# Linear attention and two channel mixers on one core: products of tokens up to eight apart made by VectorE and GpSimd instead of four

**Profile.** How to read it: one execution, slowest core, us unless ns; L and a number is a source line. 1 busy time by engine, 2 the same in 40 slices (tenths; PEclk the granted TensorE clock), 3 DMA queues, 4 the chain that set the end, 5 groups by cost and what they waited for, 6 DMA issues and landing times.

```text
span 688.8 us, 20255 instructions
## 1 busy us (share of the span) xinstructions
PE 658.9 (96%) x8860; PEld 625.7 (91%) x8860; DVE 456.6 (66%) x729; ACT 285.4 (41%) x580; POOL 315.0 (46%) x262
## 2 busy tenths in 40 slices
PE   3898999699999999999999999999999999999998
PEld 2786799699999899999999899999999899999997
DVE  6987787877877875766776875666786541212654
ACT  2145634242467522222367532213367541112674
POOL 6573875763752452651763353461773220030522
PEclk9999999899999999999999999999999999999999
DMA  8422542611201120201201220300101010000010
GB/s 191 120 84 51 157 144 72 156 49 46 54 2 58 48 62 25 71 7 36 62 2 49 57 62 3 78 21 24 29 2 36 2 37 0 1 1 1 0 36 35
DMA packets 28169, 33.93 MB, mean 49 GB/s; under 512 B 9040, under 2 KB 21072, under 8 KB 28080
## 3 DMA queue, kind: packets, MB, share of 16 engines
q1 hardware_dynamic: 26864, 30.66, 16.6%
q10 hardware_dynamic: 1216, 1.97, 1.2%
HBM read 27.31 MB, written 4.72 MB: 46 GB/s over the span
## 4 chain that ended last, share of the span: by engine, by line
PE 82%; DVE 10%; issue 3%; ACT 2%; DMA 1%; POOL 1%; SPq 0%; DVEq 0%; ACTq 0%; POOLq 0%
PE acc L910 8%; PE acc L911 7%; PE acc L915 7%; PE hb L891 7%; PE hb L892 7%; PE hb L893 7%; PE att L759 5%; PE hb L930 4%; PE hb L932 4%; PE hb L931 4%; PE acc L950 4%; PE acc L958 4%; PE acc L951 4%; PE att L808 2%; DMA k_t<-in_kT_dram 1%
## 5 line engine op out<-in xcount | busy, mean ns | idle before, releaser
L1103 ACT ACTIVATE r_hi<-hb 128x386 fp32r<-128x386 f32 (+1 forms) x96 | 47.2, 492 | 225.2 <-PE hb L893 225.1
L1491 DVE SCALAR_TENSOR_TENSOR r_lo<-hb,r_hi 128x386 fp32r<-128x386 f32 (+1 forms) x96 | 52.6, 551 | 120.0 <-ACT r_hi L1103 120.0
L1649 POOL TENSOR_TENSOR r_lo<-conv,r_hi 128x384 fp32r<-128x384 f32 x64 | 65.1, 1018 | 133.3 <-ACT r_hi L1118 133.3
L1597 POOL TENSOR_TENSOR k_t<-k_t,blocks 112x512 f32<-112x512 f32 x60 | 80.6, 1344 | 68.5 <-PE att L759 59.2
L910 PE MATMUL acc<-r_hi,w_ch_hi 128*128 128x386 f32 (+1 forms) x288 | 102.3, 355 | 6.0 <-DVE x L1499 6.0
L1516 DVE SCALAR_TENSOR_TENSOR conv<-hb,convw,conv 128x384 f32<-128x384 f32 x128 | 78.9, 616 | 35.4 <-ACT conv L1135 32.6
L891 PE MATMUL hb<-u_hi,w_ch_hi 128*128 128x386 f32 (+1 forms) x288 | 97.9, 340 | 0.0
L911 PE MATMUL acc<-r_hi,w_ch_lo 128*128 128x386 f32 (+1 forms) x288 | 97.8, 340 | 0.0
L892 PE MATMUL hb<-u_hi,w_ch_lo 128*128 128x386 f32 (+1 forms) x288 | 97.6, 339 | 0.0
L893 PE MATMUL hb<-u_lo,w_ch_hi 128*128 128x386 f32 (+1 forms) x288 | 96.9, 337 | 0.0
L915 PE MATMUL acc<-r_lo,w_ch_hi 128*128 128x386 f32 (+1 forms) x288 | 66.6, 339 | 0.0
(11 more groups left out here) (186 smaller groups left out, 1322.0 us busy)
## 6 DMA issues: line engine op xcount, KB each, us to landing
v_p<-in_vn_dram SPq DMA_DIRECT2D x12, 384.0 KB, 3.5
out_dram<-ostage SPq DMA_DIRECT2D x23, 192.0 KB, 2.0
gates<-in_fT_dram SPq DMA_DIRECT2D x20, 192.0 KB, 3.5
q_t<-in_qT_dram SPq DMA_DIRECT2D x20, 192.0 KB, 3.7
k_t<-in_kT_dram SPq DMA_DIRECT2D x20, 192.0 KB, 3.5
ostage<-in_w_ch_dram SPq DMA_DIRECT2D x14, 192.0 KB, 3.0
conv<-in_w_ch_dram SPq DMA_DIRECT2D x10, 192.0 KB, 2.4
ostage<-in_w_out_dram SPq DMA_DIRECT2D x5, 192.0 KB, 2.6
```

What stands on the lines that cost most here:

```text
L1597: nc.gpsimd.tensor_tensor(view, view, gated_by, ALU.mult).then_inc(k_ready, 1)
```

**Old kernel.**

| what | value |
|---|---|
| median of 3 runs | 692.51 us (692.18 to 694.73) |
| profiled execution, its own time | 690.67 us |
| its span | 688.8 us |
| TensorE matmul busy | 658.9 us, 96% |
| VectorE busy | 456.6 us, 66% |
| ScalarE busy | 285.4 us, 41% |
| GpSimd busy | 315.0 us, 46% |
| chain that ended last | TensorE 82%, VectorE 10%, issue 3%, ScalarE 2% |
| mean granted clock | 0.994 |

**Reference program.**

```python
B, H, S, D = 4, 8, 768, 48
f = 1.0 / (1.0 + np.exp(-f_logit))
for t in range(S):
    state = f[:, :, t, :, None] * state + np.einsum('bhd,bhe->bhde', k[:, :, t], v[:, :, t])
    y[:, :, t] = np.einsum('bhd,bhde->bhe', q[:, :, t], state)
# y as x (B, 768, 384); U 768x32, V 32x768
u = x + (x.transpose(0, 2, 1) @ U @ V).transpose(0, 2, 1)
x = u + np.maximum(u @ w_ch1, 0.0) @ w_ch2            # 384 -> 1536 -> 384
h = np.maximum(x @ w_in, 0.0)                         # 384 -> 1024
conv = sum over k of conv_w[k] * h shifted by k - 1   # along the tokens
return (h / (1 + exp(-conv))) @ w_out                 # 1024 -> 384
```

**Patch.** The group within which scores are made off TensorE grows from four tokens to eight, so level 2 (blocks of four) of the nine near duos leaves TensorE. What was one round of elementwise products with half on each engine (level 1) is now: level 1 with two halves, and level 2 in two rounds of two halves, one half by VectorE (`second_half`) and one by GpSimd (`make_near`). The first of these two rounds and its sums form a task of its own, `fours`. The sum tile holds 64 pairs for a duo where it held 16; the spread takes 8 DMAs instead of 4, into a part of `near_p`. The products now run over all 128 partitions, so the pad rows are loaded with zeros or data once. The close steps of a slot stand behind its mixer tasks in `ORDER`, where they stood ahead of the second product. In the first batch the third duo's level 1 is no longer put off by one slot.

```diff
--- before.py
+++ after.py
@@ -35,8 +35,10 @@
 EW = BLOCKS * D
 PR = 112
 STATES, EARLY_STATES = 6, 8
-NEAR = 4
-NEAR_STEPS = 3
+NEAR = 8
+NEAR_LEVELS = 3
+NEAR_STEPS = 5
+NEAR_WIDE = WIDE // NEAR
 QUADRANTS = [(par, ch) for par in range(2) for ch in range(2)]
 
 
@@ -86,8 +88,9 @@
 
 
 
-STEP_AT = {EVEN: -2, 0: -1, 1: 1, 2: 3, 3: 4, 4: 5, 5: 6, T: 7, U: 8, Y: 10}
-LATER = {(0, 0): {st: 1 for st in STEPS}, (0, 1): {st: 1 for st in STEPS}, (0, 2): {EVEN: 1, 0: 1, 1: 1, Y: -1},
+FOURS = Y + 1
+STEP_AT = {EVEN: -2, 0: -1, 1: 1, FOURS: 2, 2: 3, 3: 4, 4: 5, 5: 6, T: 7, U: 8, Y: 10}
+LATER = {(0, 0): {st: 1 for st in STEPS + [FOURS]}, (0, 1): {st: 1 for st in STEPS + [FOURS]}, (0, 2): {EVEN: 1, 0: 1, Y: -1},
          (1, 2): {Y: -1}, (2, 2): {Y: -1}}
 
 
@@ -123,7 +126,7 @@
         if b + 1 < B:
             n = DUOS * (b + 1)
             for j in range(DUOS):
-                for st in STEPS:
+                for st in STEPS + [FOURS]:
                     if j == 0 and st <= 0:
                         continue
                     s = (len(STEPS) + 1) * j + STEP_AT[st] + LATER.get((b, j), {}).get(st, 0)
@@ -143,6 +146,8 @@
             if s < 2 * N1:
                 order += [("states", n) for n, st in at.get(s - 1, []) if st == U]
             for n, st in at.get(s, []):
+                if 0 <= st < NEAR_LEVELS or st == FOURS:
+                    continue
                 order.append(("att", n, st))
                 if st == U and n + 1 < NDUO:
                     order.append(("gates", n + 1))
@@ -158,6 +163,7 @@
                 i = s - LAG1 - N1 * (part + 1)
                 if 0 <= i < CT:
                     order.append(("x2_split", b, part, i))
+            order += [("fours", n) if st == FOURS else ("att", n, st) for n, st in at.get(s, []) if 0 <= st < NEAR_LEVELS or st == FOURS]
             q = s - 2 * N1 - LAG2
             if b + 1 < B and s == 2 * N1 + 2 * N2 - 1:
                 order += [("rank", b + 1, j) for j in range(DUOS)]
@@ -195,7 +201,7 @@
 
 def on_pe(n, st):
 
-    return n < DUOS or st >= 2
+    return n < DUOS or st >= NEAR_LEVELS
 
 
 SELF_AT = numbered(lambda t: t[0] == "att" and t[2] == EVEN)
@@ -222,6 +228,16 @@
     return NEAR_STEPS * (n - DUOS) + i + 1
 
 
+def near_product(n, i):
+
+    return (NEAR_STEPS - 1) * (n - DUOS) + i
+
+
+def near_half_product(n, i):
+
+    return (NEAR_STEPS - 2) * (n - DUOS) + i - 1
+
+
 def near_duos(n):
 
     return n - DUOS + 1
@@ -394,8 +410,8 @@
         v_p = [sb("v_p0", [P, BLOCKS, D])]
         q_more = sb("q_t3", [P, WIDE])
         near_p = sb("near_p", [P, WIDE])
-        near_sums = sb("near_sums", [P, NEAR * NEAR, GROUPS])
-        near_parts = sb("near_parts", [P, 4, NEAR, GROUPS])
+        near_sums = sb("near_sums", [P, NEAR * NEAR, PAIRS])
+        near_parts = near_p[:, 0:BLOCKS * NEAR * 2].rearrange("p (part gp j g) -> p part gp j g", part=4, gp=2, j=NEAR)
         state = sb("state", [P, STATES, PAIRS, D])
         x = sb("x", [P, UNITS, DM])
 
@@ -466,6 +482,7 @@
         gates_begun, selves_begun, k_begun = sem("gates_begun"), sem("selves_begun"), sem("k_begun")
         merged_ready = sem("merged_ready")
         turned, k_end_ready = sem("turned"), sem("k_end_ready")
+        pads_ready = sem("pads_ready")
         update_done, decay_done, state_ready = sem("update_done"), sem("decay_done"), sem("state_ready")
         carried, y_done = sem("carried"), sem("y_done")
         x_copied, x_copied_last = sem("x_copied"), sem("x_copied_last")
@@ -497,11 +514,15 @@
 
         def near_moves(n):
 
-            return 16 * 4 * near_duos(n)
-
-        def fours(ap):
-
-            return ap.rearrange("p (n four) -> p four n", four=4)
+            return 16 * 8 * near_duos(n)
+
+        def eights(ap):
+
+            return ap.rearrange("p (n eight) -> p eight n", eight=NEAR)
+
+        def near_quarters(half):
+
+            return near_p[:, WIDE // 2 * half:WIDE // 2 * (half + 1)].rearrange("p (c n) -> p c n", c=4)
 
         def self_products(n):
 
@@ -570,6 +591,15 @@
                     sp.wait_ge(cleared_k, 2 * n + 2)
                 else:
                     sp.wait_ge(update_done, updates(set_before(n)))
+                if n == DUOS:
+                    sp.dma_start(k_t[0][PR:P, :].rearrange("d (u t) -> d u t", u=2),
+                                 kT[0, 0:2, 0, 0:P - PR].rearrange("u d t -> d u t")).then_inc(pads_ready, 16)
+                    sp.wait_ge(near_cleared, 1)
+                    sp.wait_ge(y_done, outputs(0))
+                    zeros = near_sums[PR:P].rearrange("p c g -> p (c g)")
+                    for buffer in (q_t[0], q_t[DUOS]):
+                        for first in range(0, WIDE, NEAR * NEAR * PAIRS):
+                            sp.dma_start(buffer[PR:P, first:first + NEAR * NEAR * PAIRS], zeros).then_inc(pads_ready, 16)
                 b, j = n // DUOS, n % DUOS
                 for par in range(1 if n < DUOS else 2):
                     sp.dma_start(k_t[set_of(n)][C * par:C * par + D, :].rearrange("d (u t) -> d u t", u=2),
@@ -609,9 +639,10 @@
                 if n > DUOS:
                     sp.wait_ge(near_added, near_duos(n - 1))
                 for part in range(4):
-                    sp.dma_start(near_parts[:, part, :, :].rearrange("p j g -> p (j g)"),
-                                 near_sums[C // 2 * part:C // 2 * (part + 1), :, :].rearrange(
-                                     "p c g -> p (c g)")).then_inc(near_moved, 16)
+                    for gp in range(2):
+                        first = C // 2 * part + P // NEAR * gp
+                        sp.dma_start(near_parts[:, part, gp, :, :].rearrange("p j g -> p (j g)"),
+                                     near_sums[first:first + P // NEAR, :, :].rearrange("p c g -> p (c g)")).then_inc(near_moved, 16)
 
             def piece(i):
                 name, t, c, w = PIECES[i]
@@ -676,7 +707,7 @@
                         load_q(DUOS)
                 elif kind == "att" and task[1] >= DUOS:
                     n, st = task[1] + 1, task[2]
-                    if st == 2:
+                    if st == NEAR_LEVELS:
                         move_near(task[1])
                     if n == DUOS + 1 and st == 0:
                         load_q(DUOS + 1)
@@ -733,7 +764,7 @@
                     own_sums(range(2))
                 if st < LEVELS:
                     c = 1 << st
-                    if near(n) and st == 2:
+                    if near(n) and st == NEAR_LEVELS:
                         pe.wait_ge(x_copied, copies(set_before(n)))
                     if (n, st) != (0, 0):
                         k_gated(pe, n, max(st - 1, 0))
@@ -1269,43 +1300,59 @@
                 if i == 0 and n > DUOS:
                     dve.wait_ge(near_moved, near_moves(n - 1))
                     dve.wait_ge(near_taken, near_duos(n - 1))
+                by_key = near_sums[:].rearrange("p (i j) g -> p i (j g)", i=NEAR)
                 if i == 0:
-                    combos, width = near_sums[:, 0::NEAR + 1, :], WIDE
+                    sums, made = near_sums[:, 0::NEAR + 1, :], near_p[:].rearrange("p (c g n) -> p c g n", g=PAIRS, n=32)
                 elif i == 1:
-                    combos, width = near_sums[:, 1:12:10, :], WIDE // 2
+                    sums = near_sums[:, 1::2 * (NEAR + 1), :]
+                    made = near_p[:, 0:WIDE // 2].rearrange("p (c g n) -> p c g n", g=PAIRS, n=32)
+                elif i == 2:
+                    made = near_p[:].rearrange("p (x h m n) -> p x h m n", x=2, h=2, n=32)
+                    for h in range(2):
+                        add = nc.vector.tensor_reduce(by_key[:, 4 * h:4 * h + 2, (4 * h + 2) * PAIRS:(4 * h + 4) * PAIRS],
+                                                      made[:, :, h], AXIS.X, ALU.add, apply_transpose=True)
+                    add.then_inc(near_summed, 1)
+                    return
                 else:
-                    combos, width = near_sums[:].rearrange("p (i j) g -> p i j g", i=NEAR)[:, 0:2, 2:4, :], WIDE
-                made = near_p[:, 0:width].rearrange("p (c g n) -> p c g n", g=GROUPS, n=32)
-                if i == 2:
-                    for first in range(2):
-                        add = nc.vector.tensor_reduce(combos[:, first], made[:, 2 * first:2 * first + 2], AXIS.X, ALU.add,
-                                                      apply_transpose=True)
-                    add.then_inc(near_summed, 1)
+                    r = i - 3
+                    sums, made = by_key[:, 2 * r:2 * r + 2, 4 * PAIRS:], near_p[:].rearrange("p (x m n) -> p x m n", x=2, n=32)
+                nc.vector.tensor_reduce(sums, made, AXIS.X, ALU.add, apply_transpose=True).then_inc(near_summed, 1)
+
+            def second_half(n, i):
+
+                q, k = eights(q_t[q_of(n)][:]), eights(k_t[set_of(n)][:])
+                dve.wait_ge(q_ready, scaled(n, 0 if i == 1 else 1))
+                dve.wait_ge(k_ready, gated(n, 0 if i == 1 else 1))
```

(120 more changed lines are left out.)

**After the run.** The edit cost 10.3% of the run time.

The changed kernel took 764.61 us (762.96 to 766.02, 4 runs) beside 693.13 us for the kernel before: ratio 1.1028, 95% interval 1.0994 to 1.1061.

A forecast was written before the change was run, and what follows sets the result against it. TensorE was taken to bound the kernel where the change acts; added VectorE and GpSimd work cost only chain waits. 692.5 - 10.9 saved + 6 of waits gave 687.5 us, range 680.5 to 696.

The forecast's parts named there:

- The saving: On TensorE among the mixer steps: each level taken off saves 1.2 us, nine duos 10.9 us.
- The cause: Between level 1 and level 3: a 10.7 us chain makes TensorE wait about 2 us in a duo, 6 us in all.
- The steps of the sum: Chain to level 3's k: q scaling 1.2, two sums 1.4, product 2.9, sum 1, product 2.9, k scaling 1.35 us.
- A round: In the chain to level 3: each new round counted as one GpSimd product of 2.9 us.
- strongest way to the other side: Stride-eight products on both engines take half longer; chain grows 4 us, six duos wait 4 us or more, 700 us; slower 0.21.
- The third duo should not wait: Third duo of each batch: its doubled step spacing should leave TensorE no wait for the chain.
- In the second duo some of it is slack: Second duo of each batch: part of the roughly 2 us TensorE wait is slack; no separate size given.

**Why the prediction was wrong.**

The prediction was 687.5 us, with 680.5 to 696 as range; the kernel took 764.61 us beside 693.13. Point by point:

**The saving was right.** Nine levels at 1.2 us were to give 10.9 us. With the level of four taken off TensorE and put nowhere, the kernel before took 680.14 us instead of 692.67, TensorE was busy 10.8 us less, and the profiled span was 10.9 us shorter.

**The cause was named, but its size was wrong, and this is the main cause of the outcome.** The prediction had TensorE wait for q and k of level 3 because two rounds of products take longer than the slots before it: 10.7 us against 9.5 less 1, so 2 us in a duo, 6 us in all. The trace after has, in the first duo of the second batch, 12.5 us against 7.4: about 5 us. In the second duo of that batch the chain is again 12.5 us long, against 6.5. In the first and second duos of the batches the waits are 11.1, 5.6, 5.1, 6.0, 4.8 and 6.0 us, and with one of 2.7 us in a third duo they come to 41.4 us. With one of the two rounds left out each wait of the second and third batch fell by 3.7 to 4.1 us, and the kernel from 764.61 to 723.85 us. With level 3 two slots later, these waits were gone in the second and third batch, but others of 1 to 3.5 us came in the second mixer, and the kernel took 757.14 us.

The steps of the sum that were too small: the scaling of q took 1.6 us, not 1.2; 0.4 us passed before GpSimd's half began, and about 0.3 us more between the later steps; a sum took 1.25 us, not 1.0; and the last scaling of k 1.65 us instead of 1.35. A round, put at one GpSimd product of 2.9 us, did take about 3 us, but for a reason the prediction did not see: here the sum was near the truth by luck. That makes the chain 1.8 us longer; the other 1.1 us of the gap are the time to hide it in, 7.4 instead of 8.5 us. VectorE began the chain 0.3 us after GpSimd's product of level 1 had ended, which itself had taken 3.15 us beside VectorE's half.

The prediction's strongest way to the other side had six waits of 4 us or more and 700 us. The six waits came, 4.8 to 11.1 us long, but its price for them had no low clock and nothing for the convolution or the pads.

**The halves of a product don't run at once.** The prediction counted a round as one GpSimd product, with VectorE's half hidden beside it. They don't overlap: VectorE's half takes 1.08 us when it is first, GpSimd's 2.04 us, and the one that comes second ends when the first is through and its own time has passed. With VectorE's halves left out GpSimd's second half took 1.99 instead of 2.93 us. With both halves on VectorE, which has more to do than GpSimd, the kernel was 7.3 us faster, and 10 us faster with a looser step table. This agrees with the Trainium skill, "SBUF — State Buffer", section "Who interferes with whom": `tensor_tensor` with both inputs in SBUF contends with GpSimd's reads, for a port pair that only one of the two engines holds at a time, and the order of issue decides who is blocked. Half on each engine was no halving.

**The clock was not in the sum.** TensorE was busy 674.9 us, and 648.1 us in the kernel that leaves the level out, with 8284 matmuls in both: 26.8 us, the second largest part of the loss, are the same work at a lower clock. After a wait of 5.1 us it ran at a granted 0.50 (1.2 of 2.4 GHz) for another 5.1 us, so this wait cost its length and about half as much again. Not every short one did: after a wait of 3.30 us the clock stayed at 1.00.

**"The third duo should not wait" was wrong.** Its own levels did with one exception not wait, but its close steps stand in the second mixer and keep VectorE from the convolution: waits of 5.4, 3.3 and 3.3 us, each 1.2 us shorter with one round left out. The prediction looked only at the consumer of the chain, not at who else queues behind it on VectorE.

**"In the second duo some of it is slack" was wrong.** It waited 5.6 to 6.0 us, in the second and third batch longer than the first duo, because its step shares a slot with the emptying of the first mixer's sums (1.48 us of VectorE in the middle of the chain). In the kernel before, moving the close steps behind these sums is a gain: 686.95 us with that alone, since TensorE's wait for them fell from 6.0 to 1.5 us. In the changed kernel it is a loss: with the steps put back it took 749.17 us. The prediction gave the move no number; it is worth -5 us beside one round and +15 us beside two. In the second and third batch the waits for level 3 in the second duos only give way to waits of 5.4 us for the mixer's sums; what is gained lies in the first batch, where the first duo's wait fell from 11.1 to 6.2 us, and in the second mixers, 7.5 us over three batches. Why these are shorter was not taken apart.

**The pads were seen as free.** Eight DMAs of 16 partitions held SyncE's queue for 5.7 us ahead of the k and q of the first near duo, and TensorE waited 6.8 us. With one DMA a buffer, issued behind the load of k, the kernel took 757.02 us and this wait was gone.

Added up: 56.4 us more idle time (41.4 for level 3, 11.9 for the convolution, 6.8 for the pads, less 2.5 us at the mixer's sums, come to 57.6), 26.8 us of low clock, and 10.8 us saved: 72.4 us. No version of the change measured faster than the kernel before. The best complete one, with a looser table, light pads and both halves on VectorE, took 733.6 us. The best kernel of the study is the one before with only the steps moved, 686.95 us, which beats both.

What stays open: in the first batch level 3 still waited 6.0 and 6.6 us in the first two duos with one round left out (11.1 and 5.6 us with both). In the changed kernel VectorE makes two pieces of the weights' low halves, of 1.9 to 2.2 us each, inside the chain of each of these duos, which is very likely the reason; no run took them away.

**What to carry to other kernels.**

When work leaves a full engine for idle ones, add up its chain against the time until the full engine wants the result, from rows that hold the neighbours' waits and the other tasks in the queues, before looking at busy shares: here VectorE was at 67% and GpSimd at 47%, and TensorE waited about 5 us or more in the first and second duo of each batch. Don't split one elementwise product between VectorE and GpSimd to halve it when both read two operands from SBUF; give it to one of them. Price each wait of 5 us or more on TensorE with the low clock behind it (half the wait again, as seen here), and try the parts of a change one by one: the reordering was worth 0.75% alone and was buried under the rest.

**What the hardware showed that was not expected.**

- VectorE's and GpSimd's products of two SBUF operands ran one after the other to within 0.2 us, whichever came first: 2.65 = 1.62 waiting + 1.03 us on VectorE, 2.93 = 0.9 + 2.04 us on GpSimd.
- GpSimd's product of 128x512 at a stride of eight tokens took 1.99 to 2.04 us alone. The 2.9 us that the trace of the kernel before has for its product at a stride of four, and that the prediction used as GpSimd's own time, already held a wait for VectorE. In the last near duo VectorE's half ends at 490.79 + 1.03 = 491.82 us, and GpSimd's 2.04 us after that:

```profile
490.79 1.03 DVE L1290 TENSOR_TENSOR near_p<-q_t,k_t 112x512 f32<-112x512 f32 x1
490.99 2.87 POOL L1614 TENSOR_TENSOR near_p<-q_t,k_t 112x512 f32<-112x512 f32 x1 [1.31 <-DVE near_sums L1285]
```

- A DMA of 16 partitions from SBUF to SBUF held SyncE's queue for 0.71 us (5.71 us for eight); one with a repeated source in its place held it for 0.75 us.
- TensorE's busy time rose by 26.8 us through the clock, in a run with 12 waits of 2.7 to 11.1 us. After the four waits of 4.8 to 6.0 us for level 3 in the second and third batch it ran at 0.50 for about 5 us; of two waits of 3.3 us one was followed by 0.50 and the other by 1.00. With one round left out, waits of 2.3 us were followed by 0.66 over 5 us.
